# Batch 0 of a decayed linear attention: running totals by matmuls, and a reordered opening

**Trace summary.** How to read it: one execution, slowest core, us unless ns; L and a number is a source line. 1 busy time by engine, 2 the same in 40 slices (tenths; PEclk the granted TensorE clock), 3 DMA queues, 4 the chain that set the end, 5 groups by cost and what they waited for, 6 DMA issues and landing times.

```text
span 778.8 us, 13125 instructions
## 1 busy us (share of the span) xinstructions
PE 710.3 (91%) x4944; PEld 683.4 (88%) x4944; DVE 503.9 (65%) x918; ACT 417.3 (54%) x913; POOL 220.8 (28%) x175
## 2 busy tenths in 40 slices
PE   0028999999999999999999999999999999999998
PEld 0027879999999979999999979999999879999998
DVE  6978858699458758597458747597448832224634
ACT  8875757665464636673464637674463621223531
POOL 0003582433430053222530053223440000113350
PEclk9998999999999999999999999999999999999999
DMA  9645540010246850010136950010136840000121
GB/s 325 201 110 144 146 176 5 1 42 1 61 120 192 218 203 21 1 42 0 61 104 193 235 203 21 0 42 1 42 103 183 227 144 37 1 1 1 42 61 61
DMA packets 42734, 73.45 MB, mean 94 GB/s; under 512 B 8784, under 2 KB 23376, under 8 KB 42672
## 3 DMA queue, kind: packets, MB, share of 16 engines
q1 hardware_dynamic: 42384, 72.23, 31.6%
q10 hardware_dynamic: 288, 0.39, 0.2%
HBM read 48.96 MB, written 4.72 MB: 69 GB/s over the span
## 4 chain that ended last, share of the span: by engine, by line
PE 83%; DVE 7%; ACT 4%; DMA 3%; issue 2%; SPq 1%; DVEq 0%; ACTq 0%
PE bank L1181 80%; DMA region<-qk 2%; PE bank L1351 1%; DVE stream L924 1%; PE bank L1262 1%; PE bank L1191 1%; PE bank L1221 1%; DMA region<-stream 1%; DVE logr L862 1%; DVE ST L954 1%; DVE qk L937 1%; DVE phasor L913 0%; DVE phasor L904 0%; SPq L333 0%; ACT scale L626 0%
## 5 line engine op out<-in xcount | busy, mean ns | idle before, releaser
L1181 PE MATMUL bank<-uT,w_sb 128*128 128x384 f32 x864 | 167.8, 342 | 0.0
L1181 PE MATMUL bank<-hT,w_sb 128*128 128x384 f32 x864 | 165.0, 337 | 0.0
L1181 PE MATMUL bank<-tok,z 128*128 128x384 f32 x864 | 158.7, 337 | 0.6 <-issue 0.2
L1181 PEld LDWEIGHTS bank<-uT,w_sb 128*128 128x128 f32 x864 | 153.1, 192 | 1.5 <-ACT uT L691 1.2
L1181 PEld LDWEIGHTS bank<-hT,w_sb 128*128 128x128 f32 x864 | 151.2, 188 | 0.3 <-DVE hT L1083 0.3
L1181 PEld LDWEIGHTS bank<-tok,z 128*128 128x128 f32 x864 | 149.3, 188 | 1.8 <-POOL tok L511 1.8
L1083 DVE SCALAR_TENSOR_TENSOR hT<-bank,hT 128x384 fp32r<-128x384 f32 x96 | 52.8, 550 | 72.0 <-ACT hT L683 71.7
L683 ACT ACTIVATE hT<-bank 128x384 fp32r<-128x384 f32 x96 | 46.5, 484 | 83.3 <-PE bank L1181 83.1
L511 POOL TENSOR_TENSOR tok<-tok_low,tok 128x768 fp32r<-128x768 f32 x20 | 38.1, 1907 | 86.8 <-ACT tok L713 86.8
L1191 PE MATMUL bank<-ident,stream 128*128 128x128 f32 x72 | 11.3, 297 | 48.6 <-DVE stream L937 48.6
L519 POOL TENSOR_TENSOR x_sb<-uT 128x384 f32<-128x384 f32 x24 | 25.1, 1074 | 102.2 <-DVE uT L1077 69.2
(11 more groups left out here) (147 smaller groups left out, 1310.7 us busy)
## 6 DMA issues: line engine op xcount, KB each, us to landing
stream<-in_qk SPq DMA_DIRECT2D x24, 384.0 KB, 3.8
tok_low<-in_w_tok SPq DMA_DIRECT2D x20, 384.0 KB, 3.5
stream<-in_a SPq DMA_DIRECT2D x19, 384.0 KB, 4.4
scale<-in_w_tok SPq DMA_DIRECT2D x16, 384.0 KB, 4.2
w_raw<-in_w SPq DMA_DIRECT2D x12, 384.0 KB, 7.6
region<-qk SPq DMA_DIRECT2D x16, 256.0 KB, 3.6
region<-stream SPq DMA_DIRECT2D x15, 256.0 KB, 3.1
stream<-in_v SPq DMA_DIRECT2D x16, 192.0 KB, 4.9
```

The lines of the kernel that those rows point to most:

```text
L1181: return t.matmul(o, lhsT, rhs, start=start, stop=stop, is_transpose=turned)
```

**Old kernel.**

| | us |
|---|---|
| median of 3 runs | 780.65 (779.03 to 780.88) |
| the profiled execution's own time | 780.54 |
| its span in the profile | 778.8 |
| TensorE (PE) busy | 710.3 (91%) |
| VectorE (DVE) busy | 503.9 (65%) |
| ScalarE (ACT) busy | 417.3 (54%) |
| GpSimd (POOL) busy | 220.8 (28%) |

**Computes.**

```python
mag = np.sqrt(a_re * a_re + a_im * a_im)
scale = np.minimum(mag, 0.999) / (mag + 1e-06)
a_re_n, a_im_n = (a_re * scale, a_im * scale)
for t in range(S):
    new_re = ar * S_re - ai * S_im          # ar, ai: a_re_n, a_im_n at token t
    new_im = ar * S_im + ai * S_re
    kv = np.einsum('bhd,bhe->bhde', k[:, :, t], v[:, :, t])
    S_re, S_im = (new_re + kv, new_im)
    y[:, :, t] = np.einsum('bhd,bhde->bhe', q[:, :, t], S_re)
# x = y with the heads side by side: (4, 768, 384)
h = xt @ U @ V                               # xt = x transposed
u = x + h.transpose(0, 2, 1)
x = u + np.maximum(u @ w_ch1, 0.0) @ w_ch2
theta = x @ w_theta
y = w_tok_r @ (x * cos(theta)) + w_tok_i @ (x * sin(theta))
u = x + y
out = u + np.maximum(u @ w_ch, 0.0)
```

**Patch.** In batch 0 the running totals are made by TensorE. Batch 0 of `a` is laid out with the tokens of a chunk on partitions; `first_sums` multiplies the log decays of a chunk with a triangular matrix that counts from the middle of the chunk, which gives totals with the features on partitions; `first_turns` does so with the angles and adds the total of the chunks before (`carry`) by a matmul with the identity. The carry is copied out of PSUM as it is, without taking whole turns off. The triangular constants lie in a free part of `region`, and the decay factors of all six chunks in `first_scale`, whose two parts lie over `logr` and `x_sb`. V is loaded behind the first Q and K, and split between their two `scaled`; the pieces of w1 and w2 come in another order, and three of the splits on GpSimd move behind quotients of the next batch.

```diff
@@ -126,8 +129,13 @@
 
         V3_raw = out_sb[0:3 * R, :, :].rearrange("p i t -> p (i t)")
         a_first = region[:, 0:10 * D].rearrange("p (c j d) -> p c j d", j=2, d=D)
+        SUMS = P + 2
+        first_consts = region[:, 10 * D:10 * D + 2 * SUMS + P]
+        from_mid = first_consts[:, 0:2 * SUMS].rearrange("p (k x) -> p k x", x=SUMS)
+        tri_turn = first_consts[:, 2 * SUMS:]
         STAGED = 2 * PIECES + KD
         TOK = 2 * C
...
+        sums_bank = (bank[0], bank[1], bank[2])
+        turns_bank = (bank[6], bank[7], bank[5], bank[2], bank[5], bank[2])
...
+        up_pieces = (0, 1, 2, 4, 5, 6)
+        down_pieces = (3, 7, 8, 9, 10, 11)
...
             load_qk(0, 1)
-            for n in range(PIECES):
+            for i in range(3):
+                sp.dma_start(V3_raw[i * R:(i + 1) * R, :], V).then_inc(s_w["V"].sem, 16)
+            for n in range(4):
                 load_piece(n)
             for c in range(3):
                 load_v(0, c)
             for i in range(3):
-                sp.dma_start(V3_raw[i * R:(i + 1) * R, :], V).then_inc(s_w["V"].sem, 16)
-            for i in range(3):
                 sp.dma_start(U3[:, :, i, :], U.rearrange("(c p) r -> p c r", p=P)).then_inc(s_w["U"].sem, 16)
-            for n in range(PIECES, STAGED):
+            for n in range(4, 2 * PIECES):
                 load_piece(n)
             to_rows(0, 0)
             load_qk(0, 2)
             to_rows(0, 1)
             gains_to_rows(0)
+            for n in range(2 * PIECES, STAGED):
+                load_piece(n)
             for b in range(B):
...
+                    if b == 1 and c < 3:
+                        split(EARLY + 1 + c)
...
+            def first_logs(c):
+
+                ln_m2, den, cor = logr[:, c, :], phasor[:, c, 1, :], qk[:, first_span(c)]
+                act.wait_ge(s_m2.sem, c + 1)
+                a.activation(ln_m2, ln_m2, ACT.Ln).then_inc(s_ln.sem, 1)
+                if c + 1 < C:
+                    first_square(c + 1)
+                act.wait_ge(s_ln.sem, c + 1)
+                a.activation(den, ln_m2, ACT.Exp, scale=0.5).then_inc(s_mag.sem, 1)
+                a.activation(cor, ln_m2, ACT.Exp, scale=-0.5, bias=ln_eps[:, :]).then_inc(s_eps.sem, 1)
+                act.wait_ge(s_eps.sem, c + 1)
+                a.activation(cor, cor, ACT.Ln, bias=1.0).then_inc(s_cor.sem, 1)
+                act.wait_ge(s_den.sem, c + 1)
+                a.activation(den, den, ACT.Ln).then_inc(s_lnden.sem, 1)
+                if c >= 1:
+                    first_decays(c - 1)
+                act.wait_ge(s_lnden.sem, c + 1)
+                a.activation(den, den, ACT.Exp, scale=-1.0).then_inc(s_rden.sem, 1)
+
+            def first_decays(c):
+
+                act.wait_ge(s_first_sum.sem, c + 1)
+                exponent = sums_bank[c % 3][:, 0:G * SUMS].rearrange("p (i x) -> p i x", x=SUMS)[:, :, 0:P]
+                for j, sign in enumerate((1.0, -1.0)):
+                    ins = a.activation(first_scale[:, j, first_span(c)].rearrange("p (i t) -> p i t", i=G), exponent,
+                                       ACT.Exp, scale=sign)
+                ins.then_inc(s_exp.sem, 1)
+
+            def first_angle(c):
+
+                act.wait_ge(s_tan.sem, c + 1)
+                angle_c = phasor[:, c, 1, :]
+                a.activation(angle_c, angle_c, ACT.Arctan, scale=-4.0).then_inc(s_atan.sem, 1)
+
+            def first_sin_cos(c):
+
+                sin, cos = phasor[:, c, 1, :], phasor[:, c, 0, :]
+                act.wait_ge(s_frac.sem, c + 1)
+                a.activation(cos, sin, ACT.Abs).then_inc(s_wrap.sem, 1)
+                act.wait_ge(s_wrap.sem, c + 1)
+                a.activation(cos, cos, ACT.Sin, scale=-SIN_TURN, bias=half_pi[:, :])
+                a.activation(sin, sin, ACT.Sin, scale=SIN_TURN).then_inc(s_phasor.sem, 1)
...
-                if b == 0 and c == 1:
-                    sin_cos(0, C - 1)
+                if b == 0 and c == 2:
                     nc.scalar.preload_act_table_set("natural_log_exp_and_others")
...
             act.wait_ge(s_const.sem, CONSTANTS)
-            first_squares(0)
-            first_squares(1)
+            first_square(0)
             for c in range(C):
-                log_magnitude(0, c)
-                if c + 2 < C:
-                    first_squares(c + 2)
-                if c >= 1:
-                    log_reciprocals(0, c - 1)
-            log_reciprocals(0, C - 1)
+                first_logs(c)
+            first_decays(C - 1)
+            gains(0)
             nc.scalar.preload_act_table_set("trig_and_small")
             for c in range(C):
-                half_angle(0, c)
+                first_angle(c)
             for c in range(C):
                 if c == G:
-                    nc.scalar.preload_act_table_set("natural_log_exp_and_others")
-                    decays(0, 0)
-                    decays(0, 1)
-                    decays(0, 2)
                     first_rows()
-                    gains(0)
                     keys_to_sbuf(0, 0)
-                    decays(0, 3)
-                    nc.scalar.preload_act_table_set("trig_and_small")
-                if c + 1 < C:
-                    sin_cos(0, c)
+                first_sin_cos(c)
...
+            def first_square_sum(c):
+
+                re, ahead, sign = a_part(0, c, 0), x_sb[:, c, :], phasor[:, c, 0, :]
+                dve.wait_ge(s_a_first[c].sem, 16)
+                d.tensor_tensor(logr[:, c, :], re, re, ALU.mult).then_inc(s_first_re.sem, 1)
+                d.tensor_scalar(sign, re, 0.0, 0.5, ALU.is_lt, ALU.mult).then_inc(s_first_sign.sem, 1)
+                dve.wait_ge(s_first_re.sem, c + 1)
+                dve.wait_ge(s_sq.sem, c + 1)
+                d.scalar_tensor_tensor(logr[:, c, :], logr[:, c, :], TINY, phasor[:, c, 1, :], ALU.max, ALU.add)\
+                    .then_inc(s_m2.sem, 1)
+                dve.wait_ge(s_first_sign.sem, c + 1)
+                d.scalar_tensor_tensor(ahead, sign, 0.25, re, ALU.subtract, ALU.mult).then_inc(s_first_abs.sem, 1)
+
+            def first_tangent(c):
+
+                mag, ahead = phasor[:, c, 1, :], x_sb[:, c, :]
+                dve.wait_ge(s_first_abs.sem, c + 1)
+                dve.wait_ge(s_mag.sem, c + 1)
+                d.scalar_tensor_tensor(mag, ahead, -4.0, mag, ALU.mult, ALU.add).then_inc(s_den.sem, 1)
+                if c + 1 < C:
+                    first_square_sum(c + 1)
+                dve.wait_ge(s_den.sem, c + 1)
+                d.tensor_scalar(ahead, logr[:, c, :], 0.5, math.log(0.999), ALU.mult, ALU.min).then_inc(s_lnr.sem, 1)
+                dve.wait_ge(s_rden.sem, c + 1)
+                d.tensor_tensor(mag, a_part(0, c, 1), mag, ALU.mult).then_inc(s_quot.sem, 1)
+                half_tangent(0, c)
+
+            def first_marks(c):
+
+                dve.wait_ge(s_exp.sem, c + 1)
+                d.tensor_copy(marks[:, :, :, c].rearrange("p e i -> p i e"),
+                              sums_bank[c % 3][:, 0:G * SUMS].rearrange("p (i x) -> p i x", x=SUMS)[:, :, P:SUMS])\
+                    .then_inc(s_marks.sem, 1)
+
+            def first_spans():
+
+                dve.wait_ge(s_marks.sem, C)
+                d.tensor_tensor(gain[:, :, :], marks[:, 1, :, 0:C - 1], marks[:, 0, :, 1:C], ALU.add).then_inc(s_span.sem, 2)
+
+            def first_carry(c):
+
+                dve.wait_ge(s_phase.sem, c + 1)
+                d.tensor_copy(carry[:, :], turns_bank[c][:, 0:D].rearrange("p (i t) -> p i t", i=G)[:, :, P - 1])\
+                    .then_inc(s_carry.sem, 1)
+
+            def first_phase(c):
+
+                if c + 1 < C:
+                    first_carry(c)
+                phase, whole = phasor[:, c, 1, :], phasor[:, c, 0, :]
+                dve.wait_ge(s_phase.sem, c + 1)
+                d.tensor_scalar(whole, turns_bank[c][:, 0:D], MAGIC, MAGIC, ALU.add, ALU.subtract).then_inc(s_round.sem, 1)
+                dve.wait_ge(s_round.sem, c + 1)
+                d.tensor_tensor(phase, turns_bank[c][:, 0:D], whole, ALU.subtract).then_inc(s_frac.sem, 1)
...
+                both, factor = qk_in[c % 2], scale[:, c % 2, :, :, :]
+                if b == 0:
+                    factor = first_scale[:, :, first_span(c)].rearrange("p j (i t) -> p i j t", i=G)
+                d.tensor_tensor(both, both, factor, ALU.mult).then_inc(s_qf.sem, 1)
...
+                dve.wait_ge(s_phasor.sem, s_phasor.at(b, c // G * G + G) if b else c + 1)
+                by = phasor_of(c, r) if b else phasor[:, c, r, :].rearrange("p (i t) -> p i t", i=G)
...
+                    if b == c == 0:
+                        first_phase(C - 1)
                     if c + 2 < C:
                         queries_keys(b, c + 2)
                     if c + 1 < C:
                         next_state(b, c)
-                    if b == c == 0:
-                        sum_turns(0, C - 1)
-                        reduce_phase(0, C - 1)
...
-            for c in range(C + 2):
```

(145 more changed lines are left out.)

19 lines of the change are left out of this document (6 added, 13 removed).

**Effect.** Faster: a run takes 0.7% less time than it did.

| | before, us | after, us |
|---|---|---|
| median of 9 runs each | 780.34 | 773.68 (772.62 to 777.01) |
| the profiled execution's own time | 780.54 | 773.47 |
| its span | 778.8 | 771.7 |

The ratio of after to before is 0.993, with a 95% interval of 0.9913 to 0.9948: the change saves 6.7 us. Run once more, beside the experiments, it took 773.67 us, at a ratio of 0.9926 (0.9906 to 0.9945).

The account below looks back on a forecast made before the run. The prediction took batch 0's serial ScalarE and VectorE opening, before TensorE is fed, as the bound. Values of chunk 1 starting 8 us earlier, plus 2 to 2.5 us from warm values, gave about 10.5 us: 770.0 us, range 765.0 to 775.5.

Parts of the forecast that it names:

- The opening bounds the program, and what is won there reaches the end: Batch 0 before TensorE is fed: serial ScalarE and VectorE work sets its end; gains there reach the program's end, no more.
- First scores near 51 us, a gain of 4 us: Batch 0's opening: second row transfer issued near 46 us, landing near 51 us, 4 us earlier than before.
- TensorE's rate in the opening: Opening matmuls: 0.47 us each cold or 0.24 us warm; nine for a chunk of turns, 4.3 or 2.2 us.
- the turns of chunk 5: Behind the first scores: 2.2 us of matmuls, with a reduction of about 1.3 us, replace chunk 5's scan and reduction.
- Values of chunk 1 near 62 us, a gain of 8 us: Batch 0's attention: values of chunk 1 should start near 62 instead of 69.92 us, a gain of 8 us.
- the slow reduction of chunk 5: Chunk 5's scan and reduction, about 2 us a step, leave the path in front of TensorE's 3.63 us wait.
- Another 2 to 2.5 us from values at the higher rate: Values in batch 0, cold before at 0.67 us for four records, may run warm if fed earlier: 2 to 2.5 us more.

**Why the prediction was right, and which terms were mis-sized.**

The change makes the kernel faster, 773.68 us (772.62 to 777.01) against 780.34 us, because the opening of batch 0, before TensorE is full, is shorter: the first scores start at 48.57 instead of 55.06 us, and the first matmul with the state at 63.19 instead of 70.35 us. From then to the end almost nothing is added and almost nothing lost. The forecast was 770.0 us, in a range of 765.0 to 775.5 us that held the time; the gain was put at 10.5 us and was 6.7 us.

**The opening bounds the program, and what is won there reaches the end: right.** The profile after has won 7.42 us at the end of batch 0's attention and 7.1 us at the end of the span.

**First scores near 51 us, a gain of 4 us: right in kind, and too small.** They started 6.49 us earlier in the first profile of the changed kernel, and 4.89 us in the second. The loop over the chunks did not get shorter: ScalarE's first table switch comes at 31.27 us, 2.16 us later than before (29.11 us), since the loop now holds the decays. What pays is behind it. From that switch to the issue of the second half of the first row transfer it took 20.25 us before and 11.83 us after. The second switch (1.28 us) and 18 small exponentials of 0.29 us each (5.3 us) are gone from it; they are 6.6 of the 8.4 us. Switch and arctangents together took 3.3 us less, since ScalarE no longer follows each arctangent with a copy, and the rest of the stretch, with most of the totals in it, took 1.4 us more. So the larger part comes from doing the decays in the loop, before the one switch, and not from matmuls being quicker than scans. This is read off the two profiles: no run kept the scans and moved the decays alone. A part that the forecast did not name is the place of V's split: put back alone into the loop, it moved the table switch to 34.09 us, and the kernel took 776.08 us. Some 2 of the 6.7 us hang on it (2.4 us by the medians, 1.8 us by the ratios to the kernel before). The unreduced carry is worth nothing that can be measured: taken from the reduced phase again, the kernel took 772.74 us. Nor does the order of the weight pieces bring any: put back, it took 773.61 us.

**TensorE's rate in the opening.** The forecast took 0.47 or 0.24 us a matmul and counted the turns of chunk 5, behind the first scores, at the quick one: 2.2 us. They took 3.5 us at the lower rate, and so did the first scores, 3.78 us behind a wait of 3.27 us. Both lay on the path. Two profiles of the same kernel had the turns of chunk 0 at one rate and at the other, 0.39 and 0.63 us for two records, and first scores at 48.57 and 50.17 us (0.55 us of this difference was there before the turns); with matmuls of constants in TensorE's idle time the turns of chunks 0 to 4 all ran at the higher rate and the scores started at 47.18 us, but the time, 774.3 us, stayed. The Trainium skill, TensorE: Matmul & The Clock Gate, Part 1, says that the number of slow matmuls at the start is "run-variable" for one and the same kernel; these profiles agree.

**Values of chunk 1 near 62 us, a gain of 8 us: near the mark, by two errors that cancel.** They started at 62.97 us, 6.95 us earlier. But the forecast had 4 us of it by the first scores and 4 us more behind them, since the slow reduction of chunk 5 (steps of 1.81 and 2.05 us, on VectorE while GpSimd split weights) would leave the path. It did, and its two steps took 0.57 us each; yet between first scores and values only 0.46 us were won (14.40 instead of 14.86 us). In its place stand chunk 5's turns, 3.5 us at the lower rate, and chunk 5's sine, which ScalarE works out ahead of a copy that TensorE then waits 1.56 us for. With these turns and their reduction moved ahead of the first scores the masks of chunk 1 came 7.54 us behind the start of the scores instead of 12.53 us (1.7 us of it since the scores themselves then ran at the higher rate), and the kernel took 770.47 us. So 3.5 us of the forecast gain were missing behind the first scores, and 2.4 us too many stood ahead of them: that the sum came near was luck.

**Another 2 to 2.5 us from values at the higher rate: this is the term that failed.** The values did run at the higher rate, 0.42 instead of 0.67 us for four records, but from the first matmul with the state to the cast of Z it took 33.39 us, against 33.65 us before: 0.26 us. Up to the masks of chunk 2 this stretch was 1.08 us shorter with the quick values, and over the next two chunks it gave 0.81 us back. In this stretch VectorE sets the pace, not TensorE. While GpSimd splits the weights, VectorE's scaling of Q and K takes 2.0 to 2.45 us, and the product of the state with the gains 1.60 us, where they take 0.95 and 0.55 us alone; the masks come every 7.08 us. Before the change the scaling waited for ScalarE's decays and so met less of the splits (from VectorE's timeline before, and GpSimd's after):

```profile
78.64 1.13 DVE L924 TENSOR_TENSOR stream<-stream,scale 128x768 f32<-128x768 f32 x1 [0.18 <-ACT scale L626]
```

```profile
66.38 4.95 POOL L534 TENSOR_TENSOR w_sb<-w_raw,w_sb 128x768 fp32r<-128x768 f32 x2 [2.15 <-ACT w_sb L867]
```

With the splits left out of the changed kernel, the masks came every 6.1 us with waits for TensorE between them, and the same stretch took 30.66 us: 2.7 us less, at the same rate of TensorE. (The old kernel without them took 30.63 us, but its values ran at the higher rate too.) In time no gain from leaving them out was seen, 774.49 us. The Trainium skill, GPSIMD Engine Reference, Specifications, lists GpSimd's SBUF interfaces as shared with VectorE, with contention for VectorE instructions in a two-port performance mode or with two SBUF inputs. The traces agree: both stretched products have two SBUF inputs, while the masks, with an input from PSUM, kept their 0.69 us. The rounding of chunk 5 before the change, 1.81 us beside a split instead of 0.37 us, has one input; in which mode it ran no run here shows.

**A cost that the forecast did not have: about 1 us in the first half of up and down.** From the cast of Z to the first mask of batch 1 it took 141.97 instead of 140.71 us, and 141.2 to 142.0 us in the eight profiles that have this order of splits. The three splits that the change puts behind quotients of the next batch meet VectorE's log decays, whose 384-column step takes 1.83 instead of 0.80 us beside them and three scans 2.15 instead of 1.56 us; TensorE then waits 0.86 us for VectorE's low part of u. With the splits in their old order that wait was gone and the stretch took 140.88 us, though the time of the whole did not change.

The sum by the first profiles: 7.16 us up to the first matmul with the state, 0.26 us in the chunks, 1.26 us given back in up and down, and 0.94 us of difference in the last 534 us, where the work is the same: 7.16 + 0.26 - 1.26 + 0.94 = 7.1 us. The last term is no gain of the change: over the 14 profiles of this case that stretch took 531.7 to 535.9 us.

What stays open: runs that end the attention of batch 0 up to 8 us earlier than the changed kernel took only 3 to 4 us less in all. In the version with the splits moved out of the chunks, 3.3 us of waits for VectorE behind the attention explain part. A further part goes with TensorE's clock. Runs of one kernel follow its mean over the program: in that same version 766.98 us at 0.998 and 774.62 us at 0.980, and in the changed kernel 772.62 to 773.68 us at 0.989 to 0.991 but 774.13 to 777.01 us at 0.980 to 0.982. In the profile of the version with constant matmuls as well, five slices of 20 us between 80 and 640 us had means of 0.91. Whether an earlier start brings such dips was not tested.

**What to carry to other kernels.**

When a serial opening is moved to another engine, look past it before adding up gains: the stage behind has its own pace, and here VectorE beside GpSimd set it at 7.08 us a chunk, whatever TensorE's rate. What takes the place of a slow step counts as well: 3.5 us of turns and a wait of 1.56 us stood where a slow reduction had been. Work that is on nobody's path, such as the split of V (1.5 us of VectorE), is cheapest in a wait of its engine; in the loop it cost 1.8 to 2.4 us, more than its own time. A load pushed back in an in-order queue delays what stands behind it: once the start of the chunks came 3.4 us earlier, Q and K behind 1.2 MB of w_tc took 9.11 us, and VectorE waited 3.00 us for them. And a milestone of one profile is one execution: two profiles of the changed kernel had their first scores 1.6 us apart.

**What the runs showed of the hardware.**

- VectorE's operations with both inputs in SBUF stretch beside a GpSimd subtraction: 0.95 to 2.45 us for 768 columns and 0.55 to 1.60 us for 384 in the changed kernel, and three scans of 128 columns from 1.05 us to 1.56, 2.15 and, beside GpSimd's late work, 3.95 us. GpSimd pays too: a split of 768 columns took 1.82 us alone, and two of them 5.23 us beside these products.
- One kernel ran the same opening matmuls at 0.22 or 0.43 us each from one execution to the next, and its first scores moved by 1.6 us, 0.55 us of which stood before those matmuls.
- Runs of one kernel followed the mean granted clock: 766.98 us at 0.998, 774.62 us at 0.980.
